# Attention, dense layer and routed experts on one core: dense-layer units moved by three slots, and five places for row sums

## The chip, the core and the metric

The kernel runs on one core of one Trainium2 chip. A core has five engines that run their own instruction streams and meet through semaphores: TensorE (PE in the profile; its weight loads are PEld), VectorE (DVE), ScalarE (ACT), GpSimd (POOL) and SyncE (SP), which here only starts transfers. The metric is the time of one execution on the device in microseconds; the median of three runs is given.

## The reference

Three layers follow one another. Only the shapes and what is computed are shown.

```
q, k, v: (4, 8, 576, 64)                      # batch, heads, positions, head dimension
scores = q @ k.T / 8                          # per head, 576 x 576
kth    = the 32nd largest score of each row
attn   = exp(score - row maximum) where score >= kth, else 0
attn   = attn / (row sum + 1e-9)
x      = attn @ v, heads side by side         # (2304, 512)

a = x @ w_a;  b = x @ w_b                     # w_a, w_b: (512, 1536)
y = (a * b) @ w_out                           # w_out: (1536, 512)

logits = y @ w_gate                           # 8 experts, each token goes to its best one
h      = relu(y[mask] @ w1[e])                # w1[e]: (512, 1024)
out[mask] = gate * (h @ w2[e])                # w2[e]: (1024, 512)
```

## The kernel before

**Halves and slots.** The 32 heads form 16 pairs. A pair's 2 x 576 rows of scores are cut into 9 tiles of 128 rows. Two pairs make one half: 18 tiles, one per slot. Halves 0 to 7 hold the attention; the program runs `half(g, ...)` on every engine for g = 0 to 10, with 3 to 6 as a hardware loop and the others written out. In slot s of half g an engine does its part for several tiles at once, each part some slots behind: TensorE makes the scores of tile s; ScalarE copies them out; VectorE finds the 32 largest of each row, for two tiles interleaved, by four MAX8 and three MATCH_REPLACE8 each; in slot s + 4 ScalarE and GpSimd turn the scores below the 32nd into zeros (`under`, `mask`) and ScalarE takes the exponential; in slot s + 5 TensorE transposes the result and ScalarE copies it; in slot s + 6 TensorE multiplies two tiles by the values; one or two slots later it spreads the reciprocals of the row sums, with which GpSimd scales the output into `xT`. In slots 3, 4, 5, 6 and 8 of each nine the queries and keys of the next pair are transposed.

**The dense layer** is woven into the same slots. Its 2304 tokens are cut into 8 chunks of 288. For one chunk there are three kinds of units. An `ab` unit (12 of them, f = 0 to 11) makes 128 columns of a and of b: 24 matmuls of 128 x 288 on TensorE (line 1061), two copies on ScalarE (lines 939 and 946), and the product a * b on GpSimd (line 562) into `hT`. A `y` unit is a share of the second product: 48 matmuls (output block d = 0 to 3 by f = 0 to 11; each stands as two instructions in the trace) at line 1073, and a copy on ScalarE when a d is complete (line 950). A `post` unit (3 of them) makes the gate's logits and turns 96 tokens for the store.

**Who does what when** is set by `mlp_schedule`, which fills a list of units for each of the 18 slots. Before the change the y units of chunk g - 3 stand in slots 0 to 7 (six matmul pairs per slot), and the ab units of chunk g - 2 in slots 8 to 17: two of them in slots 8 and 13, one in each other slot. The posts stand in slots 9, 11 and 13. On every engine a slot's dense units come after its attention work.

**The input of a chunk.** The ab units need x as two parts, `x_hi` (a rounding on ScalarE, line 968) and `x_lo` (the rest, on GpSimd, line 586). Both are made at the end of slot 7 (`LAG_X - 1`), after that slot's dense units. They are held once, so `x_hi` waits until the last ab unit of the chunk before is done. TensorE waits for `x_lo` ahead of its first ab unit.

**Three PSUM banks** (`mB`) go round over all uses in the order of the list (`bank_uses`); a use waits until the use three before has been copied out. **Weights of the second product** (`wo`) have two places, loaded by SyncE block by block, each once the block two before is done.

**Row sums** (`den`) and their reciprocals (`rec`) have two places. VectorE's add (line 678) waits for TensorE's use of the place two turns before, and ScalarE's exponential for the reciprocal two turns before.

**The end.** After the last ab unit VectorE splits the first expert's weights (lines 749 and 750), whose place overlaps the dense layer's; after the last post the tokens are sorted to experts and 25 tiles run through them.

Of the kernel before, what the change touches and what calls it, by code (L numbers as in the profile page):

```python
# [26 lines left out]
P = 128  # L27
# [8 lines left out]
Y_SLOTS = 8  # L36


def mlp_schedule(slots, n_ff, n_d, n_tok):
# [35 lines left out]
def program(nc, q, k, v, w_a, w_b, w_out, w_gate, w1, w2, out):  # L75
# [25 lines left out]
    USES = bank_uses(PLAN)  # L101
    GROUP_AT = [3, 4, 5, 6, 8]
# [11 lines left out]
    with ctx:  # L114
# [59 lines left out]
        den = sb1("den", [P, 2, 2])  # L174
        rec = sb1("rec", [P, 2, 2])
# [174 lines left out]

        def last_of(got):
# [3 lines left out]
        def mlp_units(s, ab, y):  # L355

            return [u for u in PLAN[s] if (ab if u[0] == "ab" else y)]

        def uses_of(g, kinds):

            order = [u for u in USES if u[0] in kinds]
            first = [u for u in order if u[0] in "ab"]
# [18 lines left out]
        def hidden_ready(eng, f, g):  # L381

            wait_use(eng, mlp_hidden, ("b",), ("b", f), g)
# [127 lines left out]
        def _(pool):  # L511
# [44 lines left out]
            def hidden(g, s):  # L556

                for unit in PLAN[s]:
# [6 lines left out]
            def half(g, att, carry, more, ab, y):  # L565
                for s in range(SLOTS):
# [14 lines left out]
                    if ab:  # L581
                        hidden(g, s)
# [73 lines left out]
        def _(dve):  # L656
# [11 lines left out]
            def sums(got):  # L668
# [4 lines left out]
                turn, slot = turn_no(hf, m), (turn_no(0, m) - 1) % 2  # L673
# [80 lines left out]
            made(dve, ("b", KF - 1), HALVES + 1)  # L754
# [91 lines left out]
        def _(act):  # L846
# [17 lines left out]
            def half(g, att, carry, more, ab, y):  # L864
                for s in range(SLOTS):
# [58 lines left out]
                    if gote:  # L924
                        hf, m, n = gote
                        turn, slot = turn_no(hf, m), (turn_no(0, m) - 1) % 2
# [8 lines left out]
                    for unit in mlp_units(s, ab, y):  # L935
                        kind, u = unit[0], unit[1]
                        if kind == "ab":
# [3 lines left out]

                            if u >= B_RING:
                                hidden_ready(act, u - B_RING, g)
                            elif y:
                                hidden_ready(act, KF - B_RING + u, g - 1)
# [326 lines left out]
```

## Time and profile before

| | |
|---|---|
| median of 3 runs | 1408.95 us (1408.93 to 1415.55) |
| the profiled execution | 1418.95 us, of which its span 1416.8 us |
| TensorE busy | 1248.7 us (88% of the span) |
| VectorE busy | 904.1 us (64%) |
| ScalarE busy | 714.6 us (50%) |
| GpSimd busy | 647.4 us (46%) |

The span is cut into 40 slices of some 35 us in the profile's page. TensorE is partly idle in the first slices (halves 0 and 1, where VectorE is busy throughout) and nearly always busy after; VectorE is busy up to the slice in which the attention ends, at about 886 us, and then has little to do until the experts.

A row of a timeline gives the start in us, the length in us, the engine, the line, the operation, output <- input, and in brackets the idle time of the engine ahead of it and what ended it. Matmuls overlap, so their cost is read from start to start.

### The profile page before, as it was taken

What the parts mean: (1) busy time and instruction counts of PE and PEld (TensorE: products, weight loads), DVE (VectorE), ACT (ScalarE), POOL (GpSimd) and SP (SyncE); (2) the same over time, 40 slices, a digit from 0 to 9 for tenths busy, and PEclk for the clock granted to TensorE, in tenths of its full rate; (3) what the DMA queues carried; (4) which work ended last, traced back from release to release, by engine and by line L of the source; (5) the groups of instructions that cost most, each with busy time, mean ns of one, the idle gap of its engine ahead of it and who ended that gap; (6) DMA issues with size and microseconds to landing.
All of it is one profiled execution on the core that took longest, in us unless ns stands there. A gap on an engine that the chain in (4) does not pass through costs nothing.

```text
span 1416.8 us, 26850 instructions
## 1 busy us (share of the span) xinstructions
PE 1248.7 (88%) x8576; PEld 1106.4 (78%) x8576; DVE 904.1 (64%) x2004; ACT 714.6 (50%) x1488; POOL 647.4 (46%) x616
## 2 busy tenths in 40 slices
PE   4656656999999999999999999898967999999898
PEld 3645545997988898898899898797956877777786
DVE  4999999989789878878879886000156034444400
ACT  3676666576566575566667666121211333333332
POOL 2555554454343453443444434121315477667633
PEclk9887787999999999999999999999986999999999
DMA  3121111111211202202201200206053244443100
GB/s 95 51 64 50 41 26 35 38 48 46 61 34 55 74 21 68 67 21 63 72 26 41 77 18 24 73 12 208 18 179 102 100 158 156 148 146 126 74 17 11
DMA packets 132567, 97.11 MB, mean 69 GB/s; under 512 B 61821, under 2 KB 115069, under 8 KB 132416
## 3 DMA queue, kind: packets, MB, share of 16 engines
q1 hardware_dynamic: 125728, 79.20, 18.5%
q0 software_dynamic: 4000, 11.28, 2.2%
q10 hardware_dynamic: 2688, 4.72, 1.1%
q8 instruction: 82, 1.34, 0.4%
q14 instruction: 69, 0.57, 0.1%
HBM read 85.74 MB, written 11.27 MB: 68 GB/s over the span
## 4 chain that ended last, share of the span: by engine, by line
PE 68%; issue 16%; DVE 6%; POOL 6%; ACT 3%; POOLq 1%; DMA 0%; SPq 0%; ACTq 0%; DVEq 0%
PE mB L1061 22%; PE mB L1073 13%; PE sB L1105 6%; PE oB L1128 5%; PE tB L1165 5%; PE mB L1207 4%; PE sB L1207 3%; PE sB L1212 3%; DVE work L714 2%; PE mB L1212 2%; POOL xg L610 2%; POOL x_lo L586 1%; POOL out_dram L616 1%; DVE top L702 1%; POOL xgT_lo L623 1%
## 5 line engine op out<-in xcount | busy, mean ns | idle before, releaser
L702 DVE MAX8 top<-work 128x8 f32<-128x576 f32 x432 | 305.3, 748 | 1.0
L540 POOL TENSOR_TENSOR score<-score,under 128x576 f32<-128x576 f32 x144 | 185.0, 1284 | 260.2 <-ACT under L889 259.8
L1061 PE MATMUL mB<-x_hi,w_hi 128*128 128x288 f32 x768 | 240.0, 312 | 25.8 <-POOL x_lo L586 25.8
L1061 PE MATMUL mB<-x_lo,w_hi 128*128 128x288 f32 x768 | 233.5, 304 | 0.0
L1061 PE MATMUL mB<-x_hi,w_lo 128*128 128x288 f32 x768 | 232.8, 303 | 0.0
L749 DVE CAST e_hi<-e_raw 128x4096 fp32r<-128x4096 f32 x16 | 47.2, 2948 | 284.9 <-PE mB L1061 134.5
L714 DVE MATCH_REPLACE8 work<-top,work 128x576 f32<-128x576 f32 x288 | 211.8, 743 | 0.0
L1073 PE MATMUL mB<-hT,wo 128*128 128x288 f32 x768 | 194.9, 407 | 1.0 <-ACT b_sb L946 1.0
L1061 PEld LDWEIGHTS mB<-x_hi,w_hi 128*128 128x128 f32 x768 | 151.2, 197 | 28.1 <-issue 15.9
L1073 PEld LDWEIGHTS mB<-hT,wo 128*128 128x128 f32 x768 | 142.1, 190 | 36.9 <-ACT b_sb L946 1.4
L562 POOL TENSOR_TENSOR hT<-hT,b_sb 128x288 f32<-128x288 f32 x96 | 78.6, 819 | 188.1 <-ACT b_sb L946 186.0
L1165 PE MATMUL tB<-ident,score 128*128 128x128 f32 x720 | 116.3, 295 | 45.0 <-ACT score L931 41.9
L1061 PEld LDWEIGHTS mB<-x_lo,w_hi 128*128 128x128 f32 x768 | 151.4, 197 | 0.0
L1061 PEld LDWEIGHTS mB<-x_hi,w_lo 128*128 128x128 f32 x768 | 151.1, 197 | 0.0
L702 DVE MAX8 top<-score 128x8 f32<-128x576 f32 x144 | 105.1, 756 | 59.1 <-ACT score L874 56.5
L1128 PE MATMUL oB<-pT,vsb 128*64 128x128 f32 (+1 forms) x1600 | 111.4, 292 | 32.9 <-ACT pT L904 17.0
L889 ACT ACTIVATE under<-score,edge 128x576 bf16<-128x576 f32 x144 | 112.0, 778 | 47.4 <-DVE edge L711 47.4
L1165 PEld LDWEIGHTS tB<-ident,score 128*128 128x128 f32 x720 | 85.0, 148 | 64.8 <-ACT score L931 34.2
L1128 PEld LDWEIGHTS oB<-pT,vsb 128*64 128x64 f32 x1600 | 91.7, 151 | 49.0 <-ACT pT L904 27.3
L931 ACT ACTIVATE score<-score,negm 128x576 f32<-128x576 f32 x144 | 112.8, 783 | 33.6 <-POOL score L540 33.1
L874 ACT COPY score<-sB 128x576 f32<-128x576 f32 x144 | 91.5, 636 | 73.4 <-PE sB L1105 67.3
L904 ACT COPY pT<-tB 128x640 f32<-128x640 f32 x144 | 98.9, 687 | 55.8 <-PE tB L1165 43.1
(140 smaller groups left out, 2488.7 us busy)
## 6 DMA issues: line engine op xcount, KB each, us to landing
e_raw<-in_moe_w_dram SPq DMA_DIRECT2D x16, 2048.0 KB, 11.6
wo<-in_moe_w_out_dram SPq DMA_DIRECT2D x32, 768.0 KB, 4.4
rows_dram<-yrow ACTq DMA_DIRECT2D x24, 192.0 KB, 2.0
qraw<-in_q_dram SPq DMA_DIRECT2D x32, 128.0 KB, 2.3
kraw<-in_k_dram SPq DMA_DIRECT2D x32, 128.0 KB, 2.5
vsb<-in_v_dram SPq DMA_DIRECT2D x32, 128.0 KB, 2.5
hT<-in_moe_w_a_dram SPq DMA_DIRECT2D x16, 192.0 KB, 3.8
hT<-in_moe_w_b_dram SPq DMA_DIRECT2D x16, 192.0 KB, 2.8
```

Of the source, the lines that this page charges most:

```text
L540: pool.tensor_tensor(score[:, m % RING, 0:S], score[:, m % RING, 0:S], under[:, m % 2, :], ALU.subtract).then_inc(masked, 1)
L702: ins = dve.max(best8, src)
L714: dve.match_replace(work[:, u, :], best8, src, GONE).then_inc(steps, 1)
L874: act.copy(score[:, m % RING, 0:S].rearrange("p (a c) -> p a c", a=2), sB[:, :, 0:CH]).then_inc(scores_copied, 1)
L889: act.activation(under[:, m % 2, :], score[:, m % RING, 0:S], ACT.Relu, bias=edge[:, m % RING:m % RING + 1], scale=-STEEP).then_inc(under_ ...
L904: act.copy(pT[:, m % 2, :], tB[:, 0:KT * P]).then_inc(p_copied, 1)
L931: act.activation(score[:, m % RING, 0:S], score[:, m % RING, 0:S], ACT.Exp, bias=negm[:, m % RING:m % RING + 1], scale=SCALE, accum_out=de ...
L1061: ins = pe.matmul(bank[:, 0:CH], ww[:, w, kk, at], x[:, kk, :], start=n == 0, stop=n == 3 * KD - 1)
L1073: ins = pe.matmul(bank[:, 0:CH], wo[:, d % 2, f, :], hT[:, f, :], start=f == 0, stop=f == KF - 1)
L1128: ins = pe.matmul(oB[d, out_at:out_at + (REST if mixed else P)], vsb[:, jj, i, d], at, start=i == 0, stop=i == KT - 1)
L1165: ins = pe.transpose(tB[:, i * P:(i + 1) * P], score[:, m % RING, i * P:(i + 1) * P], ident[:, :])
L1207: pe.matmul(bank, hi[:, f * P:(f + 1) * P], w[:, ds(at + c * 512 + f * stride, 512)], start=f == 0 and n == 0, stop=False)
```

## The change

`mlp_schedule` fills the slots otherwise. Nine ab units (f = 0 to 8) stand in slots 9 to 17, one per slot; the last three (f = 9, 10, 11) in slots 0, 1 and 2 of the next half. The y units stand in slots 3 to 8, eight matmul pairs per slot. The posts keep slots 9, 11 and 13. `x_hi` and `x_lo` keep slot 7. Since a chunk's ab units now lie in two halves, the counts that engines wait for are taken with `young(u)` (f below 9: this half's chunk; other units: the chunk before). Half 2 now has nine ab units, and half 10 three in front of its y units. `den` and `rec` get five places, and the two waits look five turns back.

```diff
-Y_SLOTS = 8
+Y_FROM, AB_FROM = 3, 9
+TURNS = 5
...
     plan = [[] for _ in range(slots)]
-    y_slots = Y_SLOTS
+    late = slots - AB_FROM
+    for f in range(late, n_ff):
+        plan[(f - late) * Y_FROM // (n_ff - late)].append(("ab", f))
     work = [(d, f) for d in range(n_d) for f in range(n_ff)]
+    y_slots = AB_FROM - Y_FROM
     for s in range(y_slots):
         share = work[len(work) * s // y_slots:len(work) * (s + 1) // y_slots]
...
-                plan[s].append(("y", d, fs[0], fs[-1] + 1))
-    for f in range(n_ff):
-        plan[y_slots + f * (slots - y_slots) // n_ff].append(("ab", f))
+                plan[Y_FROM + s].append(("y", d, fs[0], fs[-1] + 1))
+    for f in range(late):
+        plan[AB_FROM + f].append(("ab", f))
     for t in range(n_tok):
-        plan[y_slots + 1 + 2 * t].append(("post", t))
+        plan[AB_FROM + 2 * t].append(("post", t))
...
-        den = sb1("den", [P, 2, 2])
-        rec = sb1("rec", [P, 2, 2])
+        den = sb1("den", [P, TURNS, 2])
+        rec = sb1("rec", [P, TURNS, 2])
...
+        def young(u):
+
+            return u[0] in ("ab", "a", "b") and u[1] < NEXT
...
-                if not (isinstance(hf, int) and turn_no(hf, m) <= 2):
-                    dve.wait_ge(rec_spread, turn - 2)
+                if not (isinstance(hf, int) and turn <= TURNS):
+                    dve.wait_ge(rec_spread, turn - TURNS)
...
-            made(dve, ("b", KF - 1), HALVES + 1)
+            made(dve, ("b", KF - 1), HALVES + 2)
...
-                        if not (isinstance(hf, int) and turn <= 2):
-                            act.wait_ge(rec_ready, turn - 2)
+                        if not (isinstance(hf, int) and turn <= TURNS):
+                            act.wait_ge(rec_ready, turn - TURNS)
...
                         if not (isinstance(g, int) and g == 2):
-                            made(act, ("b", KF - 1), g - 1)
+                            made(act, ("b", KF - 1), g)
```

TensorE's order in the loop, slot 8 before the change: the transposes of the attention, three transposes of the next queries, and then the first ab unit behind its wait for `x_lo`.

```order
L1165 MATMUL tB<-ident,score 128x128 [waits p_copied,exp_done]
L1165 MATMUL tB<-ident,score 128x128 x4
L1017 MATMUL tB<-ident,qraw 128x128 x3
L371 REGISTER_ALU [waits x_low]
L1061 MATMUL mB<-x_hi,w_hi 128x288 [waits mlp_act]
L1061 MATMUL mB<-x_lo,w_hi 128x288
L1061 MATMUL mB<-x_hi,w_lo 128x288
```

The same place after the change: behind the three transposes stand eight matmuls of the second product, and then slot 9's scores begin.

```order
L1179 MATMUL tB<-ident,score 128x128 [waits p_copied,exp_done]
L1179 MATMUL tB<-ident,score 128x128 x4
L1031 MATMUL tB<-ident,qraw 128x128 x3
L1087 MATMUL mB<-hT,wo 128x288 x8
L1115 REGISTER_ALU [waits qk_low]
L1119 MATMUL sB<-k_hi,q_hi 128x288 [waits scores_copied]
L1119 MATMUL sB<-k_lo,q_hi 128x288
L1119 MATMUL sB<-k_hi,q_lo 128x288
```

And slot 9 after the change, from the product with the values (line 1142 is line 1128 of before) to the wait for `x_lo` (the register instruction at line 384) and the first ab unit.

```order
L1142 MATMUL oB<-pT,vsb 64x128 [waits o_copied,p_copied]
L1142 MATMUL oB<-pT,vsb 64x128 x9
L1155 REGISTER_ALU
L1159 MATMUL oB<-ident,rec 64x128 [waits rec_ready]
L1159 MATMUL oB<-ident,rec 64x128
L1170 REGISTER_ALU
L1179 MATMUL tB<-ident,score 128x128 [waits p_copied,exp_done,qk_copied]
L1179 MATMUL tB<-ident,score 128x128 x4
L384 REGISTER_ALU [waits x_low]
L1075 MATMUL mB<-x_hi,w_hi 128x288 [waits mlp_act]
```

The wait for `x_lo` has moved behind eight matmuls of the second product and behind the attention work of slot 9.

ScalarE's order in the loop around the rounding of x, before: it follows the copy of the fourth y block, which ends with slot 7.

```order
L950 COPY yT<-mB 128x288 [waits mlp_done]
L965 ISA
L371 ISA [waits x_copied]
L968 REGISTER_ALU [waits mlp_done]
L968 REGISTER_ALU
L968 ISA
L968 COPY x_hi<-xT 128x1152
```

After the change the order reads alike, but the copy is that of the third y block (line 964), which TensorE completes in the middle of slot 7, and the fourth is copied at the end of slot 8.

```order
L964 COPY yT<-mB 128x288 [waits mlp_done]
L979 ISA
L982 REGISTER_ALU [waits mlp_done,x_copied]
L982 REGISTER_ALU
L982 ISA
L982 COPY x_hi<-xT 128x1152
```

Behind that copy TensorE still has twelve matmul pairs of the fourth y block to do, four of them in slot 7.

## Rows read from the trace of the kernel before

**Rows 1.** The page: busy time of TensorE, and the chain's shares by engine.

```profile
PE 1248.7 (88%) x8576; PEld 1106.4 (78%) x8576; DVE 904.1 (64%) x2004; ACT 714.6 (50%) x1488; POOL 647.4 (46%) x616
PE 68%; issue 16%; DVE 6%; POOL 6%; ACT 3%; POOLq 1%; DMA 0%; SPq 0%; ACTq 0%; DVEq 0%
```

**Rows 2.** Stretches: length; PE, PEld, DVE, ACT, POOL busy; TensorE clock; DMA share; GB/s.

```profile
343.00:457.30 114.30, 109.62 (x880) 100.47 (x878) 96.33 (x233) 72.72 (x164) 50.05 (x59) 0.97 0.19 50
457.30:571.30 114.00, 108.64 (x882) 99.51 (x880) 96.84 (x240) 72.78 (x164) 50.09 (x59) 0.99 0.19 51
```

**Rows 3.** TensorE's waits, 302 to 984 us: total us, times, longest.

```profile
PE mB L1061 <- POOL x_lo L586: 23.1, 7, 4.2
PE sB L1105 <- POOL q_lo L525: 5.2, 3, 1.9
```

**Rows 4.** Timeline of ScalarE, TensorE, GpSimd around slot 8 of half 5.

```profile
461.47 0.40 ACT L950 COPY yT<-mB 128x288 f32<-128x288 f32 x1 [1.28 <-PE mB L1073]
461.88 1.16 ACT L968 CAST x_hi<-xT 128x1152 fp32r x1
...
462.60 0.49 PE L1017 MATMUL tB<-ident,qraw 128*128 128x128 f32 x3
...
463.35 2.62 POOL L586 TENSOR_TENSOR x_lo<-xT,x_hi 128x1152 fp32r<-128x1152 f32 x1 [4.07 <-ACT x_hi L968]
...
466.10 0.40 PE L1061 MATMUL mB<-x_hi,w_hi 128*128 128x288 f32 x1 [3.01 <-POOL x_lo L586]
467.25 0.78 ACT L931 ACTIVATE score<-score,negm 128x576 f32<-128x576 f32 x1 [0.99 <-POOL score L540]
```

**Rows 5.** Stretches of 7 us from each chunk's first ab matmul (halves 2 to 9).

```profile
242.70:249.70 7.00, 6.99 (x34) 7.00 (x34) 6.97 (x19) 3.13 (x10) 3.72 (x6) 0.60 0.71 182
351.60:358.60 7.00, 6.95 (x32) 6.95 (x33) 5.32 (x12) 1.88 (x5) 3.51 (x6) 0.57 0.69 177
466.10:473.10 7.00, 7.00 (x41) 7.00 (x42) 5.26 (x12) 2.23 (x6) 4.01 (x6) 0.76 0.68 185
580.00:587.00 7.00, 6.91 (x31) 6.92 (x32) 5.33 (x12) 1.89 (x6) 3.48 (x6) 0.55 0.71 191
696.00:703.00 7.00, 6.96 (x43) 6.97 (x43) 5.29 (x12) 2.27 (x6) 4.05 (x6) 0.79 0.67 183
806.50:813.50 7.00, 6.94 (x52) 6.94 (x53) 2.70 (x6) 2.78 (x9) 4.15 (x7) 1.00 0.01 2
904.60:911.60 7.00, 6.96 (x32) 6.96 (x33) 0.00 (x0) 0.80 (x2) 0.36 (x1) 0.58 0.01 2
977.30:984.30 7.00, 6.91 (x35) 6.91 (x36) 0.00 (x0) 0.80 (x2) 0.82 (x2) 0.65 0.78 294
```

**Rows 6.** The chain of waits and TensorE's timeline: one ab unit; two slots with y.

```profile
375.68 3.20 PE mB L1061 x24
...
561.81 3.08 PE L1073 MATMUL mB<-hT,wo 128*128 128x288 f32 x12
564.51 0.51 PE L1105 MATMUL sB<-k_hi,q_hi 128*128 128x288 f32 x1
```

**Rows 7.** TensorE's timeline of half 2: slot 7, slot 8, and slot 0 of half 3.

```profile
236.00 1.33 PE L1165 MATMUL tB<-ident,score 128*128 128x128 f32 x5
...
242.71 0.58 PE L1061 MATMUL mB<-x_hi,w_hi 128*128 128x288 f32 x1 [2.74 <-POOL x_lo L586]
...
304.31 0.30 PE L1105 MATMUL sB<-k_hi,q_hi 128*128 128x288 f32 x1
```

**Rows 8.** VectorE's timeline: the first MAX8 of two successive pairs of tiles.

```profile
550.42 1.42 DVE L702 MAX8 top<-score 128x8 f32<-128x576 f32 x2
...
561.05 1.42 DVE L702 MAX8 top<-score 128x8 f32<-128x576 f32 x2
```

**Rows 9.** A stretch behind the third return of the loop.

```profile
648.00:660.00 12.00, 12.00 (x78) 9.98 (x78) 8.17 (x22) 6.22 (x13) 3.45 (x4) 0.87 0.12 28
```

**Rows 10.** The page's DMA issues: KB each, median us to landing.

```profile
wo<-in_moe_w_out_dram SPq DMA_DIRECT2D x32, 768.0 KB, 4.4
```

More of the change, by code:

```diff
@@ L101, in program @@
     USES = bank_uses(PLAN)
+    NEXT = SLOTS - AB_FROM
     GROUP_AT = [3, 4, 5, 6, 8]
@@ L349, in spread_at, with turn_slot @@
             return None
+        def turn_slot(m):
+            return (turn_no(0, m) - 1) % TURNS
         def last_of(got):
@@ L355, in mlp_units @@
         def mlp_units(s, ab, y):
-            return [u for u in PLAN[s] if (ab if u[0] == "ab" else y)]
+            return [u for u in PLAN[s] if (ab if young(u) else y)]
+        def young(u):
+            return u[0] in ("ab", "a", "b") and u[1] < NEXT
         def uses_of(g, kinds):
             order = [u for u in USES if u[0] in kinds]
-            first = [u for u in order if u[0] in "ab"]
+            first = [u for u in order if young(u)]
             if isinstance(g, int) and g == 2:
@@ L379, in copied, with hidden_ready @@
             wait_use(eng, mlp_act, ("a", "b", "y", "rows", "logits"), use, g)
-        def hidden_ready(eng, f, g):
-            wait_use(eng, mlp_hidden, ("b",), ("b", f), g)
+        def hidden_ready(eng, f, chunk):
+            wait_use(eng, mlp_hidden, ("b",), ("b", f), chunk + (2 if f < NEXT else 3))
         def bank_of(use):
@@ L554, in scale_x, with hidden @@
                                    ALU.mult).then_inc(x_copied, 1)
-            def hidden(g, s):
-                for unit in PLAN[s]:
+            def hidden(g, units):
+                for unit in units:
                     if unit[0] == "ab":
@@ L580, in half @@
                     scale_x(spread_at(g, s, att, carry))
-                    if ab:
-                        hidden(g, s)
+                    hidden(g, mlp_units(s, ab, y))
                     if s == LAG_X - 1 and ab:
@@ L672, in sums @@
                 hf, m, n = got
-                turn, slot = turn_no(hf, m), (turn_no(0, m) - 1) % 2
+                turn = turn_no(hf, m)
+                slot = turn_slot(m)
                 heads = 1 if m % TILES == TILES - 1 else 2
                 dve.wait_ge(exp_done, n + 1)
-                if not (isinstance(hf, int) and turn_no(hf, m) <= 2):
-                    dve.wait_ge(rec_spread, turn - 2)
+                if not (isinstance(hf, int) and turn <= TURNS):
+                    dve.wait_ge(rec_spread, turn - TURNS)
                 dve.tensor_scalar(rec[:, slot, 0:heads], den[:, slot, 0:heads], 1e-9, None, ALU.add
@@ L925, in half @@
                         hf, m, n = gote
-                        turn, slot = turn_no(hf, m), (turn_no(0, m) - 1) % 2
+                        turn, slot = turn_no(hf, m), turn_slot(m)
                         act.wait_ge(masked, n + 1)
-                        if not (isinstance(hf, int) and turn <= 2):
-                            act.wait_ge(rec_ready, turn - 2)
+                        if not (isinstance(hf, int) and turn <= TURNS):
+                            act.wait_ge(rec_ready, turn - TURNS)
                         a = 0 if TILE[m % TILES][0] is None else TILE[m % TILES][0]
@@ L940, in half @@
                             made(act, ("b", u), g)
+                            chunk = g - 2 if young(unit) else g - 3
                             if u >= B_RING:
-                                hidden_ready(act, u - B_RING, g)
+                                hidden_ready(act, u - B_RING, chunk)
                             elif y:
-                                hidden_ready(act, KF - B_RING + u, g - 1)
+                                hidden_ready(act, KF - B_RING + u, chunk - 1)
                             act.copy(b_sb[:, u % B_RING, :], mB[:, bank_of(("b", u)), 0:CH]).then_inc(mlp_act, 1)
@@ L1037, in mlp_bank @@
                         continue
-                    if isinstance(half_of, int) and half_of == 2 and before[0] not in "ab":
+                    if isinstance(half_of, int) and half_of == 2 and not young(before):
                         continue
-                    if isinstance(half_of, int) and half_of == HALVES + 2 and before[0] in "ab":
+                    if isinstance(half_of, int) and half_of == HALVES + 2 and young(before):
                         continue
@@ L1071, in mlp_unit @@
                         if d == 0:
-                            hidden_ready(pe, f, g - 1)
+                            hidden_ready(pe, f, g - 3)
                         ins = pe.matmul(bank[:, 0:CH], wo[:, d % 2, f, :], hT[:, f, :],
@@ L1143, in half @@
                             cols = slice(a * REST, (a + 1) * REST) if mixed else slice(0, P)
-                            of = rec[:, slot, 0 if mixed else a:1 if mixed else a + 1]
+                            of = rec[:, turn_slot(m), 0 if mixed else a:1 if mixed else a + 1]
                             ins = pe.matmul(oB[a * D:(a + 1) * D, at:at + (REST if mixed else P)],
```

## The prediction

> **What bounds the kernel now.** I read the page first, then the waits of TensorE, then stretches of the span, then timelines around the places the diff touches. The page shows TensorE busy for 88% of the span and most of the chain [rows 1]. The stretches say it more sharply: a steady half (slot 7 to slot 7) lasts 114 us, TensorE is busy 109 of it, VectorE only 97 [rows 2]. So from slot 8 of half 2 (243 us) to the end of the dense layer the time is TensorE's own work plus its rests, and VectorE has some 17 us of slack per half. The reader is to see in the waits that between 302 and 984 us TensorE rests for hardly anything but `x_lo`: 7 times, 23.1 us; the other entry is three rests of 5.2 us in all at slot 0 [rows 3]. These three stand where the hardware loop returns and none where it is entered or left, so I take them as the loop's price; the change leaves them.
>
> The timeline shows how the `x_lo` wait comes about [rows 4]. The fourth y block is copied at 461.47, `x_hi` follows at 461.88, `x_lo` at 463.35 and takes 2.62 us, and TensorE, through with its attention work at about 463, starts at 466.10 after 3.01 us of rest. Behind the rest the clock is down. In 7 us of ab matmuls at a granted clock of 1.00 there are 52; behind six of the other seven rests there are 31 to 43, at 0.55 to 0.79 (half 2 is the eighth, 34) [rows 5].
>
> **What the change removes.** The wait for `x_lo` moves from slot 8 to slot 9. `x_hi` now starts when the third y block is copied. Call its start T. By rows 4 `x_lo` ends at T + 4.1 (461.88 to 465.97). TensorE finished the third block 0.5 us before T, and has until its first ab unit: four matmul pairs in slot 7, the attention of slot 8, eight pairs, the attention of slot 9. A y matmul pair costs (564.51 - 561.81) / 6 = 0.45 us [rows 6], so twelve are 5.4; two slots' attention cost about 2.3 each (worked out below). That is T + 9.5, later than x_lo by 5 us. In the halves without attention (8 and 9) twelve pairs alone give T + 4.9 against T + 4.1: hidden, barely. So I cost all seven waits of halves 3 to 9 at zero afterwards.
> - Rests: 23.1 us [rows 3].
> - Clock behind them: (52 - n) matmuls at 7 / 52 = 0.135 us, with n = 32, 41, 31, 43, 52, 32, 35 for halves 3 to 9 [rows 5]: 98 matmuls, 13.2 us. The Trainium skill, "TensorE: Matmul & The Clock Gate", section "What's actually happening", says that the throttled state is the default and activity lifts it; by that rule no rest means no fall, and the sum keeps this term. The other reading is among the rivals.
>
> **What it moves.** (a) Half 2 starts its ab units one slot later, and has nine. Until slot 8 the pace there is VectorE's, 10.6 us per two slots [rows 8]. Slot 7's transposes stand at 236.00 and the first ab unit at 242.71 [rows 7]. Slot 9's transposes come two slots after slot 7's, at about 246.6, and the first ab unit at 247.2. Before: from 242.71 to 304.31, 61.6 us for 12 units of 3.2 (38.4) [rows 6], 9 slots of attention, and 18 slow matmuls (2.4 us) [rows 5]; so a slot's attention is (61.6 - 38.4 - 2.4) / 9 = 2.3 us. After: 9 units (28.8), 8 slots (18.4), the slow start again (2.4, since TensorE still idles before it): 247.2 + 49.6 = 296.8 instead of 304.3. That is 7.5 us earlier. (b) The three units that are missing there, 9.6 us, are done in half 10. Every half between has twelve as before. Net +2.1 us.
>
> (c) Eight instead of six y pairs per slot: a slot takes 2.3 + 3.6 = 5.9 us; a slot with one ab unit 5.5; both above VectorE's 5.3 [rows 8]. So TensorE bounds every slot evenly, and its total of matmuls is unchanged: 0. Slots 8 and 13 lose their second unit; what VectorE waits less there is off the path, with its 17 us of slack per half: 0.
>
> (d) Slot 8's exponential, which stands behind `x_lo` and the mask, starts at T + 5.4 and ends about T + 6.3 [rows 4]; TensorE's transposes of slot 9 wait for it. TensorE gets there after 5.4 of y, slot 8's 2.3 and most of slot 9's: about T + 9, so 2 to 3 us of cover. If it were gone, each of the five attention halves would pay up to its old rest of 3 us. Cost taken: 0; bound: 15 us plus the clock.
>
> (e) SyncE: the third y block's weights are asked for when block 0 is done, now in slot 4 instead of slot 1. Behind that wait stand loads of values and of the next queries and keys, which wait for slot 8's transposes anyway. Block 2 starts some 10 us after block 0 ends; a load lands in 4.4 us [rows 10]. 0.
>
> (f) Banks: f = 9 takes the bank that f = 8's b has just left, as block 0 of y did behind f = 11. With attention between them it is covered; without it, the same place of the round waits as before. 0.
>
> (g) Five places for sums: VectorE waits less for TensorE's spreading. VectorE is not the bound. 0.
>
> (h) The end: VectorE's split of the first expert still waits for the last ab unit of the last chunk, and the same y and post units follow it. 0.
>
> **Sum,** against the profiled execution: 1416.8 - 23.1 - 13.2 + 2.1 = 1382.6 us of span; with the 2.15 us around it, 1384.8 instead of 1418.95, that is 34.2 us less. The profiled execution is 10 us longer than the median of the runs. The rests are lengths of ScalarE's and GpSimd's instructions and should be the same there, so I take the 34 us from the median: 1408.95 - 34 = 1375 us.
>
> **Rivals.**
> 1. *The rests go, the clock falls anyway.* The gain is 23.1 - 2.1 = 21 us: 1388. For it: one of the three loop rests of under 2 us is followed by a clock of 0.87 in 12 us [rows 9], which costs 12 x 0.13 = 1.6 us; three per run would be 4.7. Half 7's rest of 2.6 us left the clock at 1.00 [rows 5], so how it falls is not fixed. Against it: between the rests the rows stay near 1.00. The same skill page, section "A second HAM failure mode: psum-queue depth-cycling", tells of a matmul stream whose short rests between groups make the clock swing; that rule would speak for this rival, and rows 2 show hardly any such swing (0.97 and 0.99 over a half that has the known slow stretch in it).
> 2. *The wait moves to the exponential of slot 9* (d). Halves 3 to 7 keep rests (23.1 less the two of 4.2 in halves 8 and 9, so 5 x 2.9) and slow clock: 5 x 2.9 + (20 + 11 + 21 + 9 + 0) x 0.135 = 14.5 + 8.2 = 22.7 us; the gain is 11.5: 1397. For it: ScalarE and GpSimd are in order, and x_lo stands ahead of the mask. Against: the cover of 2 to 3 us counted above.
> 3. *VectorE becomes the bound.* Its floor is 9 pairs of tiles x 10.6 = 96 us per half, and the forecast for a half is 114 less 3.0 and 1.9 = 109. For it to bind, waits for exponentials would have to add over 13 us; before, all its idle time is 17. If it did at 112 us: 5 x 3 less gain, 1390.
> 4. *Slower.* A TensorE that never rests draws the clock down under the load of long stretches. A matmul at the lower level takes twice as long, so with the rests gone the gain of 34 is used up once TensorE spends 68 us more at that level (besides the known slow stretches), about a tenth of 243 to 984 us; at 90 us the kernel is 11 us slower: 1420. For it: only that no row of before shows so long a stretch without a rest. Against: halves that are 95% busy run at 0.97 and 0.99 with the slow stretch behind their rest counted in [rows 2, 5].
>
> **How the numbers follow.** The forecast (all waits gone, clock kept) has 70%; rival 1 12%; rivals 2 and 3 together 12%; slower 3%; the last 3% are small mixtures around no change. What a measurement of this kernel can tell from no change is about 0.5%, 7 us. Faster 0.94, same 0.03, slower 0.03. The forecast's own range is 1367 to 1385 (half 2's shift by 4 us either way, the clock term by its spread). The whole range reaches to rivals 1 and 3: 1364 to 1393.
>
> **What would show it.** In the profile after: no row of `x_lo` among TensorE's waits in halves 3 to 9, and a granted clock of 1.00 in the 7 us behind each chunk's first ab unit except half 2's; a half of about 109 us; half 3 starting near 297 us; half 10 longer by three units; VectorE idle some 13 us per half. A wait of the transposes (line 1179) on the exponential once per half would show rival 2. The forecast is wrong if the halves stay at 114 us, or if TensorE's busy time, not its idle time, moves.

## Result and profile after

The changed kernel takes 1370.26 us (median of 4 runs, 1368.72 to 1376.31) against 1409.38 us before (1408.93 to 1415.55): ratio 0.973, 95% interval 0.970 to 0.976, so 39 us less where 34 were forecast. Its profiled execution took 1369.34 us with a span of 1367.3 us, 49.5 us less than the span before. Some six of those 49.5 us are not the work that was moved, as the next section shows.

The page of the profile after, TensorE's busy time and clock, and the chain:

```profile
PE 1228.0 (90%) x8576; PEld 1089.1 (80%) x8576; DVE 909.2 (66%) x2004; ACT 712.9 (52%) x1488; POOL 647.1 (47%) x616
...
PEclk9777787999999999999999999999977999999999
...
PE 71%; issue 16%; DVE 7%; POOL 3%; ACT 2%; POOLq 0%; DMA 0%; SPq 0%; ACTq 0%; DVEq 0%
```

TensorE is busy 20.7 us less with the same 8576 matmuls [rows 1], and idle 28.8 us less. Of the 20.7 us, 18.0 lie ahead of the experts (893.4 against 875.5 us), and there the granted clock from the first ab unit to the last rose from 0.97 to 1.00. So most of it is clock. `x_lo`, eight times 2.6 us of the chain before, is nowhere in the chain after; that is about half of what GpSimd's share of the chain lost.

The same halves after, from one x_lo to the next (length; busy times; clock; DMA share; GB/s):

```profile
340.50:448.50 108.00, 106.63 (x880) 97.88 (x879) 97.97 (x246) 72.51 (x163) 50.19 (x60) 1.00 0.20 53
448.50:556.60 108.10, 106.65 (x881) 97.91 (x880) 97.02 (x237) 72.51 (x163) 50.19 (x60) 1.00 0.20 53
```

Against [rows 2]: 108 us instead of 114, clock 1.00 instead of 0.97 and 0.99, VectorE's work nearly unchanged, so that it is idle 10 to 11 us per half. TensorE's waits from 236 us to the end of the dense layer, after:

```profile
PE sB L1119 <- POOL q_lo L538: 4.2, 3, 1.4
PE oB L1142 <- ACT pT L917: 1.3, 1, 1.3
PE mB L1075 <- ACT b_sb L960: 1.0, 2, 0.5
PE tB L1179 <- issue: 0.8, 1, 0.8
PE sB L1119 <- ACT score L887: 0.5, 1, 0.5
```

The entry for `x_lo` [rows 3] is gone, the loop's three rests remain, and no wait on the exponential has taken its place. The waits for `pT` and `score` and the one put down to `issue` stand ahead of 245 us, at the start of half 2. Here is the timeline after around slots 7 to 9 of a steady half (compare [rows 4]):

```profile
554.72 0.40 ACT L964 COPY yT<-mB 128x288 f32<-128x288 f32 x1 [0.31 <-PE mB L1087]
555.11 1.15 ACT L982 CAST x_hi<-xT 128x1152 fp32r x1
556.56 2.66 POOL L598 TENSOR_TENSOR x_lo<-xT,x_hi 128x1152 fp32r<-128x1152 f32 x1 [3.05 <-ACT x_hi L982]
...
558.12 4.05 PE L1087 MATMUL mB<-hT,wo 128*128 128x288 f32 x16
...
561.48 0.19 ACT L944 ACTIVATION_READ_ACCUMULATOR score<-score,negm 128x1 f32 x1
...
564.34 0.77 PE L1179 MATMUL tB<-ident,score 128*128 128x128 f32 x5
...
564.87 0.38 PE L1075 MATMUL mB<-x_hi,w_hi 128*128 128x288 f32 x1
```

`x_lo` ends at 559.22 and the first ab unit starts at 564.87: 5.6 us to spare, forecast 5. The exponential of slot 8 ends at 561.67 and the transposes that need it start at 564.34: 2.7 us to spare, forecast 2 to 3. Behind the first ab matmuls the clock is at its upper level, in half 2 too:

```profile
245.70:252.70 7.00, 7.00 (x56) 7.00 (x55) 6.95 (x15) 3.46 (x8) 3.31 (x6) 1.00 0.79 227
453.60:460.60 7.00, 7.00 (x70) 6.56 (x68) 6.84 (x17) 4.00 (x9) 3.20 (x6) 1.00 0.76 211
```

The counts are above 52 because other, shorter matmuls lie in these stretches; the clock is what answers to [rows 5]. Half 2's start, and slot 0 of half 3 (compare [rows 7]):

```profile
244.97 0.74 PE L1179 MATMUL tB<-ident,score 128*128 128x128 f32 x5 [0.85 <-issue]
245.46 0.38 PE L1075 MATMUL mB<-x_hi,w_hi 128*128 128x288 f32 x1
...
292.17 0.30 PE L1119 MATMUL sB<-k_hi,q_hi 128*128 128x288 f32 x1
```

### The profile page after: what moved, and what is told of

It is laid out like the page before. It is cut to its first block, busy times and chain, and to the rows that moved or that the text cites. A ratio compares the mean times of both kernels' runs of the same rounds, so it can differ in the third digit from the quotient of the medians.

```text
span 1367.3 us, 26842 instructions
## 1 busy us (share of the span) xinstructions
PE 1228.0 (90%) x8576; PEld 1089.1 (80%) x8576; DVE 909.2 (66%) x2004; ACT 712.9 (52%) x1488; POOL 647.1 (47%) x616
## 4 chain that ended last, share of the span: by engine, by line
PE 71%; issue 16%; DVE 7%; POOL 3%; ACT 2%; POOLq 0%; DMA 0%; SPq 0%; ACTq 0%; DVEq 0%
PE mB L1075 22%; PE mB L1087 14%; PE sB L1119 6%; PE oB L1142 5%; PE tB L1179 5%; PE mB L1221 4%; PE sB L1221 4%; PE sB L1226 3%; DVE work L727 3%; PE mB L1226 2%; POOL xg L622 2%; DVE top L715 1%; PE tB L1031 1%; PE mB L1095 1%; PE tB L1256 1%
## 5 line engine op out<-in xcount | busy, mean ns | idle before, releaser
L1075 PE MATMUL mB<-x_hi,w_hi 128*128 128x288 f32 x768 | 233.6, 304 | 1.0 <-ACT b_sb L960 1.0
L1075 PE MATMUL mB<-x_lo,w_hi 128*128 128x288 f32 x768 | 226.6, 295 | 0.0
L1075 PE MATMUL mB<-x_hi,w_lo 128*128 128x288 f32 x768 | 226.3, 295 | 0.0
L1075 PEld LDWEIGHTS mB<-x_hi,w_hi 128*128 128x128 f32 x768 | 144.2, 188 | 1.6 <-ACT b_sb L960 1.4
L1075 PEld LDWEIGHTS mB<-x_lo,w_hi 128*128 128x128 f32 x768 | 144.5, 188 | 0.1
L1075 PEld LDWEIGHTS mB<-x_hi,w_lo 128*128 128x128 f32 x768 | 144.5, 188 | 0.0
L1142 PE MATMUL oB<-pT,vsb 128*64 128x128 f32 (+1 forms) x1600 | 107.9, 286 | 31.8 <-ACT pT L917 16.5
L1142 PEld LDWEIGHTS oB<-pT,vsb 128*64 128x64 f32 x1600 | 88.7, 148 | 47.2 <-issue 25.1
```

The source lines that it names most:

```text
L1075: ins = pe.matmul(bank[:, 0:CH], ww[:, w, kk, at], x[:, kk, :], start=n == 0, stop=n == 3 * KD - 1)
L1142: ins = pe.matmul(oB[d, out_at:out_at + (REST if mixed else P)], vsb[:, jj, i, d], at, start=i == 0, stop=i == KT - 1)
```

## Two stretches to compare kernels by

The whole time of a run mixes the dense stretch with the experts, which no kernel here changes. So for each profile I also give when VectorE begins to split the first expert's weights, which it does as soon as the last ab unit is done ("dense"), and the time from its rounding of the eighth expert's weights to the end ("last expert"). Both come from the one profiled execution of each kernel. The ratio is against executions of the kernel before in the same batch, whose medians were 1409.4 us in the batch of the result, 1410.4 for e1 to e4, 1413.3 for e5 to e8 and 1411.9 for e9 to e12. Medians of different batches can therefore differ by some 3 to 4 us without a cause in the kernels.

| kernel | median us | ratio to before (95%) | dense, us | last expert, us |
|---|---|---|---|---|
| before | 1409.4 | | 1021.5 | 100.8 |
| changed | 1370.3 | 0.970 to 0.976 | 978.1 | 94.5 |
| e1 five places alone | 1412.0 | 0.997 to 1.003 | 1021.7 | 100.9 |
| e2 moved units alone | 1370.9 | 0.966 to 0.977 | 979.3 | 94.8 |
| e3 before, x in slot 6 | 1385.4 | 0.976 to 0.985 | 986.0 | 100.9 |
| e4 before, TensorE kept busy in the wait | 1407.1 | 0.993 to 1.000 | 1016.6 | 94.4 |
| e5 changed, x in slot 8 | 1398.0 | 0.985 to 0.994 | 1007.6 | 93.4 |
| e6 moved by two slots, x in slot 6 | 1375.4 | 0.967 to 0.978 | 981.4 | 100.9 |
| e7 as e4, written-out halves only | 1413.3 | 0.998 to 1.002 | 1022.6 | 94.9 |
| e8 changed, loop written out | 1365.5 | 0.962 to 0.971 | 973.4 | 92.4 |
| e9 before, loop written out | 1396.8 | 0.986 to 0.994 | 1000.3 | 94.4 |
| e10 as e4, loop written out | 1394.3 | 0.985 to 0.991 | 995.7 | 100.9 |
| e11 as e3, loop written out | 1370.0 | 0.967 to 0.973 | 976.9 | 94.2 |
| e12 as e8, y in four slots | 1380.7 | 0.975 to 0.981 | 989.2 | 92.7 |

The last expert takes either about 101 or 92 to 95 us, in kernels of both plans. The profile of before has the long one and that after the short one: 6 us of the 49.5 between the profiles are this. The dense stretch accounts for the other 43.4. What lies between the two stretches took 294.0 to 297.8 us over all the profiles (294.5 before, 294.7 after).

## Experiments

The theory: the gain is TensorE's rests ahead of `x_lo` and the slow clock behind them. Rivals: the even load of one unit per slot, and the five places for row sums.

**One part alone.** e1 is the kernel before with `TURNS = 5` and places, waits and index as in the change; e2 is the changed kernel with:

```diff
-TURNS = 5
+TURNS = 2
```

> The kernel before with five places for row sums and reciprocals and nothing else. My theory (the gain is TensorE's rests ahead of x_lo and the slow clock behind them): VectorE and ScalarE wait less for the places, but they are not the bound, so 1409 us within 3. Rival (the places free VectorE and with it the transposes): 5 us or more below 1409.

> The changed kernel with two places as before, so the moved units alone. My theory: 1370 us within 3. Rival (the places carry a part): between 1375 and 1400.

Measured: 1412.0 and 1370.9 us, and the dense stretch within 1.2 us of the kernel each was made from. The five places do nothing that can be measured; the moved units are the whole gain.

**The wait hidden in another way.** e3 is the kernel before with x made one slot earlier:

```diff
-LAG_EXP, LAG_REC, LAG_TURN, LAG_V, LAG_X = 4, 4, 5, 6, 8
+LAG_EXP, LAG_REC, LAG_TURN, LAG_V, LAG_X = 4, 4, 5, 6, 7
```

> The kernel before with all its units where they were (two ab units in slots 8 and 13, six y pairs per slot), but x_hi and x_lo made at the end of slot 6 instead of slot 7. My theory: the wait for x_lo is hidden by the slot-7 work, the clock stays up, and the time is 1370 us within 4, since nothing else in the move matters. Rival (the even load, one unit per slot, gives the gain): the rests go but the doubled slots still cost, so about 1385 to 1400, with rests of TensorE on the exponential or the scores behind slots 8 and 13.

Measured 1385.4 us. The theory's 1370 was missed, and the number lies at the lower edge of the rival's range, but not with the rests behind the doubled slots that the rival needs. TensorE's waits of e3 between 300 and 986 us:

```profile
PE sB L1105 <- POOL q_lo L525: 5.1, 3, 1.9
PE tB L1165 <- ACT score L931: 3.1, 2, 1.5
PE tB L1165 <- issue: 1.1, 2, 0.7
```

No `x_lo`, and nothing behind slots 8 and 13. The transposes wait for the exponential in two halves: in every second half `x_hi` waits in slot 6 for GpSimd's last piece of `xT`, and the mask stands behind `x_lo`. And the loop's rests are 2.0 us longer than in the changed kernel (5.1 + 1.1 against 4.2).

The expectations of e11 and e12 below name a further cost: 0.2 us for each slot with y units, of which this plan has eight and the changed one six. It was read from the first two scores after an ab unit and after y units, here in the changed kernel:

```profile
309.02 0.30 PE L1119 MATMUL sB<-k_hi,q_hi 128*128 128x288 f32 x1
309.15 0.29 PE L1119 MATMUL sB<-k_lo,q_hi 128*128 128x288 f32 x1
...
314.25 0.51 PE L1119 MATMUL sB<-k_hi,q_hi 128*128 128x288 f32 x1
314.60 0.30 PE L1119 MATMUL sB<-k_lo,q_hi 128*128 128x288 f32 x1
```

It is 0.13 us from start to start after an ab unit and 0.35 after y units. But a slot with an ab unit has a longer step too, from the transposes to the first ab matmul (0.22 us in e3, at 678.46):

```profile
678.21 0.49 PE L1017 MATMUL tB<-ident,qraw 128*128 128x128 f32 x3
678.46 0.38 PE L1061 MATMUL mB<-x_hi,w_hi 128*128 128x288 f32 x1
678.68 0.30 PE L1061 MATMUL mB<-x_lo,w_hi 128*128 128x288 f32 x1
```

Whether the plans differ in total is seen where neither kernel rests and the loop does not return, from the first ab matmul of half 6 to that of half 7, in e3 and in the changed kernel:

```profile
678.46:784.86 106.40, 106.40 (x882) 97.87 (x880) 94.54 (x238) 72.40 (x164) 49.99 (x59) 1.00 0.22 61
672.83:779.20 106.37, 106.37 (x882) 97.85 (x879) 97.09 (x237) 72.42 (x163) 50.12 (x60) 1.00 0.21 59
```

106.4 us in both, with TensorE busy throughout: neither the two more slots with y units nor the two doubled slots cost anything there. So the 7.9 us between the dense stretches have another source. The three loop halves are 6.3 us longer, of which 3.1 + 2.0 are the rests above; the other 1.6 us come with half 2, where the transposes wait 3.3 us for the exponential and the clock is at 0.72 in the 7 us behind the first ab matmul. The other 7 us of the distance in medians is largely the last expert, long in e3.

**The distance that matters.** e5 puts the rest back into the changed plan, with x at the end of slot 8 (`LAG_X = 9`), one slot ahead of the first ab unit:

> The changed kernel with x_hi and x_lo made at the end of slot 8 instead of slot 7, one slot ahead of the first ab unit as in the kernel before. Theory (what counts is how much of TensorE's work lies between the last y block's copy and the first ab unit): the wait returns. x_lo then ends 4.2 us after the fourth y block; slot 9's attention covers about 2.9 of it, so a rest of 1.5 us in the five attention halves and 4.2 in the two last, 16 us, and with slow clock behind them up to 12 more: 1386 to 1398 us. Rival (the new plan is faster for the even load, wherever x_lo stands): within 4 us of 1370.

Measured 1398.0 us, at the upper edge: 28 us above the changed kernel in medians, 24 if each is taken against its own batch, and 29.5 in the dense stretch. The even load alone is worth little: with the rests back most of the gain is gone. Its waits (300 to 1008 us), the first ab matmul of half 5, and 7 us from there:

```profile
PE mB L1075 <- POOL x_lo L598: 16.7, 7, 4.2
```

```profile
577.02 0.39 PE L1075 MATMUL mB<-x_hi,w_hi 128*128 128x288 f32 x1 [1.71 <-POOL x_lo L598]
```

```profile
577.00:584.00 7.00, 6.98 (x57) 6.98 (x58) 6.92 (x16) 3.36 (x8) 2.36 (x3) 1.00 0.65 195
891.80:898.80 7.00, 7.00 (x45) 7.00 (x46) 0.00 (x0) 1.54 (x4) 0.81 (x1) 0.76 0.01 2
```

The rests are 1.7 and 4.2 us, as worked out from the chain of copies (1.5 and 4.2). Half 2, ahead of this window, has one of 3.4 us. Behind the short ones the clock stayed up but once (0.76, in half 6); behind the long ones, in halves 8 and 9, it was down, and in half 2 too (0.69).

**Two slots instead of three**, with the same distance between x and the first ab unit: `Y_FROM, AB_FROM = 2, 8` and `LAG_X = 7`.

> The changed plan shifted by two slots instead of three (ab in slots 8 to 17 and 0 to 1, y in 2 to 7), one unit per slot, with x_hi and x_lo made in slot 6. The distance from x_lo to the first ab unit is that of the changed kernel, and half 10 has one ab unit less (3.2 us). In slot 6 of every second half x_hi also waits for GpSimd's last xT piece, which cost the kernel with x early 1.5 us of TensorE each in two halves. Theory: 1370 - 3 + 3, so 1370 us within 3. Rival (slots 7 to 9 matter for something else): more than 5 away.

Measured 1375.4 us: missed, and by its number just inside what the rival said (more than 5 away). Two of its four runs are at 1372, two at 1379, and its profile has the long last expert, 6.4 us more than the changed kernel's. In the dense stretch it is 3.3 us behind. Half 3 starts 4.6 us later with one more ab unit done (3.2 us), so 1.4 us are lost at the start, where TensorE waits 2.6 us for the exponential and the clock is 0.67 from 241 to 248 us. The other 1.9 us come later, 1.4 of them in the loop halves, whose rests are 0.6 us longer. The waits on the exponential that e3 had in the loop are not there, though the expectation counted them. No sign that the third slot matters for itself, but no run separates it from the start of half 2.

**Is the slow clock worth what was put on it?** e4 leaves every wait in the kernel before and gives TensorE idle matmuls in it:

```diff
+                        filled = mlp_bank(("a", 0), g)
+                        for _ in range(FILL):
+                            pe.matmul(filled[:, 0:P], ident[:, :], ident[:, :], start=True, stop=True)
                         pe.wait_ge(x_low, g - 2 + 1)
```

> The kernel before with 12 idle matmuls of the identity (24 instructions of about 0.11 us, 2.6 us) ahead of each wait for x_lo, into the bank that the first ab unit then overwrites. The wait stays as long, only TensorE is busy in it. Theory that activity holds the clock: the rests stay on the path but the slow stretches behind them go, so 13 us less, about 1395 us, granted clock 1.00 behind each x_lo. Rival (the clock falls at these places whatever TensorE does): 1409 us, or above if the idle matmuls overrun the wait.

Measured 1407.1 us, ratio 0.996, so the time is nearer to the rival's 1409 than to the 1395 forecast. The clock did what the theory says, at all eight places (1.00 over 7 us), but the time did not follow. Stretches of e4: behind the first return of the loop (two), and behind the x_lo waits of halves 5 and 7 (two).

```profile
412.60:419.00 6.40, 4.75 (x34) 4.02 (x35) 4.32 (x11) 1.31 (x2) 2.33 (x3) 0.68 0.18 40
419.00:426.00 7.00, 7.00 (x32) 5.66 (x31) 1.89 (x6) 3.31 (x7) 0.64 (x2) 0.81 0.00 1
...
581.00:588.00 7.00, 6.85 (x51) 6.86 (x52) 5.45 (x13) 2.50 (x8) 4.25 (x7) 1.00 0.60 149
697.10:704.10 7.00, 6.96 (x52) 6.97 (x53) 5.34 (x13) 2.49 (x8) 4.14 (x6) 1.00 0.57 148
```

Behind `x_lo` the 52 matmuls are back [rows 5]. Outside the loop, from one `x_lo` to the next and from the last one to the last ab unit, the stretches that begin in halves 2, 6, 7, 8 and 9 are shorter by 2.6, 1.4, 0, 2.5 and 2.2 us, 8.7 in all; the slow matmuls of [rows 5] for these places give (18 + 9 + 0 + 20 + 17) x 0.135 = 8.6. But the two first halves of the loop got 2.1 and 2.4 us longer and the third no shorter, with new rests and a slow clock where the loop returns. The longer loop body seemed to be the reason; the test was with idle matmuls only in the written-out halves (`FILL if isinstance(g, int) else 0`).

> The kernel before with the 12 idle matmuls only in the halves that are written out (2, 7, 8, 9), not in the loop body. In the kernel with them everywhere the clock stayed at 1.00 behind every x_lo, the written-out halves got 8.7 us shorter in all, and the loop halves did not, because the longer loop body brought rests and slow clock at its return. Theory (activity holds the clock, the rest of the loss was the return): 8.7 us less than before, 1401 us; halves 3 to 6 as in the kernel before. Rival (nothing net, the gain was chance): 1409.

Measured 1413.3 us: missed, and so was its reason. TensorE's waits of e7, 300 to 1023 us:

```profile
PE mB L1065 <- POOL x_lo L587: 15.2, 6, 3.0
PE oB L1132 <- issue: 7.5, 3, 2.5
PE sB L1109 <- POOL q_lo L526: 4.8, 3, 1.7
```

The loop body is that of the kernel before, instruction for instruction, but the code ahead of it is longer by the idle matmuls of half 2, and now each return has a second rest of 2.5 us in the middle of the products with the values, where the profile names nothing that is waited for. The three loop halves together are 8.3 us longer and eat the gain outside. Up to the end of the loop e7 changes nothing but those idle matmuls, so the return's price seems to depend on where the loop's code lies. The Trainium skill, "Runtime: NRT & Kernel Launch", section "Instruction fetch mechanics", says that a taken branch whose target lies outside the stretch being held must fetch it before going on. The rests at the return fit that rule; no run here shows the fetch itself, and for the second rest, which stands 3.9 us behind the return, the cause stays open.

**Without the loop.** e8 is the changed kernel, e9 the kernel before, with halves 3 to 6 written out:

```diff
-            with eng.Fori(3, HALVES - 1) as g:
-                body(g, att=True, carry=True, more=True, ab=True, y=True)
+            for g in range(3, HALVES - 1):
+                body(g, att=True, carry=True, more=True, ab=True, y=True)
```

> The changed kernel with halves 3 to 6 written out on the four compute engines instead of a loop. Theory: the three rests at slot 0 (4.2 us in all) belong to the loop's return and go, with the first matmuls behind them at half speed: about 5 us less, 1365 us. Rival (they are waits for q_lo, as the profile names them): same 1370 us and the rests stay.

> The kernel before with halves 3 to 6 written out. No engine returns in a loop, so this is the base for the next kernel. Theory: the three rests at slot 0 (5.2 us) and the one slow stretch behind them (1.6) go; the seven rests at x_lo and their slow clock stay: about 1403 us (the kernel before is 1409 to 1413).

e8: 1365.5 us, as expected, every rest at slot 0 gone and all its runs (1364.5 to 1367.2) below all those of the changed kernel. The profile had named `q_lo` as what those rests wait for; it was the return. Its steady halves are 106.4 us instead of 108.0. e8 is the fastest kernel of the study. e9: 1396.8 us, 13 to 15 below the kernel before where 7 were expected. Its stretches show why: behind the first ab matmul of halves 2 to 5, then of half 8, and one half.

```profile
242.60:249.60 7.00, 7.00 (x53) 7.00 (x54) 6.97 (x19) 3.85 (x12) 4.00 (x6) 1.00 0.76 192
348.60:355.60 7.00, 7.00 (x52) 7.00 (x53) 5.25 (x12) 2.82 (x8) 4.08 (x6) 1.00 0.70 182
...
885.10:892.10 7.00, 6.92 (x40) 6.92 (x41) 0.00 (x0) 1.11 (x3) 0.83 (x2) 0.76 0.01 2
...
345.90:455.10 109.20, 106.62 (x879) 97.90 (x878) 96.48 (x238) 72.88 (x164) 50.09 (x59) 1.00 0.19 52
```

Without the loop the rests at `x_lo` in halves 3 to 7 are 2.6 us (before, 3.0 in halves 3 to 6), and behind four of these five the clock stayed up, as it did behind the 2.7 us of half 2; behind those of 4.2 us it fell as before, though less deep. Why the rests are shorter without the loop no run shows. So a steady half is 109.3 us, where the loop's was 114.

**The idle matmuls again, on that base** (e10), and **the early x again** (e11):

> The kernel before, written out, with the 12 idle matmuls ahead of each wait for x_lo. Theory (activity holds the clock; the earlier two filler kernels lost their gain at the loop's return): all slow stretches behind x_lo go and nothing comes in, so 12 to 15 us less than the written-out kernel before, about 1389 us, with clock 1.00 from 240 us to the end of the dense layer. Rival (the slow clock costs nothing net): within 4 us of the written-out kernel before.

> The kernel before, written out, with x_hi and x_lo made in slot 6: old plan with its two doubled slots, no rest ahead of x_lo, no loop return. What stays of its distance to the changed plan written out (1365.5 us): transposes that wait 1.5 us for the exponential in two halves, and two more slots with y units per half, whose change to the scores costs 0.2 us each. Theory: 1371 us within 3. Rival (the doubled slots cost by themselves): 1378 or more.

e10: 1394.3 us, 2.5 less than e9, which by the number is the rival's (within 4 us), and which the spread of e9's runs (1392.4 to 1401.2) would hide; 4.5 less in the dense stretch. The 12 to 15 were wrong, since they assumed slow stretches that e9 does not have. Halves 3 to 6 are 109.3 us with and without the idle matmuls; where e9's clock was down (behind the x_lo of halves 7, 8 and 9) e10 is shorter by 1.5 us each, and there the clock is back:

```profile
885.00:892.00 7.00, 7.00 (x54) 7.00 (x54) 0.00 (x0) 1.64 (x5) 1.60 (x2) 1.00 0.00 0
```

This speaks for the mechanism in both directions: with TensorE active in the wait the clock stayed up behind all eight waits, in e4 and in e10, and where it had stayed up anyway, activity bought nothing. The penalty for a rest is real but not fixed.

e11: 1370.0 us, as expected to within a microsecond. The old plan with its doubled slots, rid of the rest and of the loop, is 4.5 us behind e8 (3.5 in the dense stretch). That the number came out as expected is luck in part, since the 3 us put on the y units are not there: halves without a rest take 106.4 us in both kernels. The 3.5 us are two halves of 107.4 us, with a rest of 0.8 us on the exponential in each, and the same 3.3 us of waiting in half 2 as in e3. Nothing is left for the doubled slots.

**An uneven load on purpose** (e12): e8 with `Y_FROM = 5`, so twelve matmul pairs in each of slots 5 to 8, and slots 2 and 4 without a dense unit.

> The changed kernel, written out, with the y units in slots 5 to 8 (twelve matmul pairs each) and the last three ab units in slots 0, 1 and 3; slots 2 and 4 have no dense unit. A deliberately uneven load. Theory (TensorE's total is what counts, and scores in VectorE's reach run some slots ahead): the same as the even plan or up to 3 us less for two changes fewer per half, 1363 to 1366 us. Rival (the even load matters): 1370 or more, with VectorE or TensorE waiting around slots 2 and 4.

Measured 1380.7 us, 15 above e8: the 1363 to 1366 was missed and the rival was right. TensorE's waits of e12, 236 to 990 us:

```profile
PE tB L1179 <- ACT score L944: 8.6, 7, 1.9
PE oB L1142 <- ACT ox L935: 6.5, 6, 1.6
```

Where they stand, in the timeline of e12 in one half:

```profile
417.90 0.77 PE L1179 MATMUL tB<-ident,score 128*128 128x128 f32 x5 [1.02 <-ACT score L944]
...
427.00 0.80 PE L1142 MATMUL oB<-pT,vsb 128*64 128x64 f32 x20 [0.96 <-ACT ox L935]
```

These are 15.1 us of new rests against 15.9 us of dense stretch, and no gain for two changes fewer per half. TensorE reaches a tile's transposes before its exponential (a rest of 1.02 us), and the product with the values before `ox` is copied (0.96 us). So evenness does matter in one direction: a slot that is too short for TensorE lets it run up against the chain of search, mask and exponential, and that time is not won back; a slot that is too long is harmless while that chain has slack, as e11 shows.

## Why the prediction held, point by point

**What bounds the kernel, and what is removed: right.** All seven waits for `x_lo` are gone, with the spare time forecast, and so is the eighth. The clock is at its upper level (1.00) from the first ab unit, at 245 us, to the last. VectorE is idle 10 to 11 us per half, forecast 13. e5 brings most of the rests back (20.1 of 25.8 us) and with them 24 to 28 of the 39 us.

**(a) Half 2: right in kind, 4.6 us too small.** Half 3 starts at 292.2 us, forecast 296.8, before 304.3. The first ab unit came at 245.5 and not at 247.2, and the term of 2.4 us for a slow start was wrong: I had kept it because TensorE still idles there, but the attention work of slots 8 and 9 now runs directly into the first ab unit, at clock 1.00.

**(b) Three units in half 10, (d) the exponential, (e) SyncE's loads, (g) five places, (h) the end: right,** as far as the profile shows: no wait of these kinds is new behind half 2's start. For (g) e1 is the test. For (d) e3 shows the same mechanism where the cover is missing: 1.5 us. **(f) Banks** were put at nothing and cost 0.5 us, one wait of TensorE on `b_sb` more than before.

**(c) The y units at eight per slot, costed at 0: right.** A half without rests takes 106.4 us with the units of either plan (e3, e8, e11).

**The loop's rests, taken as unchanged:** they fell from 5.2 to 4.2 us, and the slow stretch behind the third return [rows 9] did not come; 2.6 us that the forecast had not counted. In e2, whose plan is the same, they are 4.9 us, so part of this is chance.

**The rests themselves: mis-sized by 2.0 us.** A rest of 3.0 us is counted from the modelled end of the transposes. Where there is none, the first ab matmul starts 0.24 us before that end, as the rows of e3 at 678.21 and 678.46 show (0.38 us in halves 8 and 9), so each rest was worth that much more.

**The sum.** For the dense stretch the terms give 34.2 us and the trace 43.4: 12.1 up to half 3 (forecast 7.5), 18.8 in the three loop halves to slot 0 of half 6 (forecast 16.0), 12.4 from there to the last ab unit (forecast 10.7). The misses named above, 4.6, 2.6 and 2.0 less 0.5, are 8.7 of the 9.2 us. The medians differ by 39.1. The step from the profile to the median, "the same there", was the weakest: the profiled execution of before lies at the upper end of its runs (1418.95 us; over the batches they reached from 1404.6 to 1419.9), with the long last expert (6.3 us more than after), and since the clock's fall behind a rest varies, its slow stretches need not be those of the median. How much of the 4 us between 43.4 and 39.1 is either is open, and so is how much of the 39.1 is last expert. The mechanism was right, but that 34 came as near to 39 as it did is luck in part: the terms were 9 us short of what the profiles show, and the base they were taken from was not the median's.

**The rivals.** That the clock falls anyway did not happen in the changed kernel; that the wait moves to the exponential, that VectorE binds and that long activity draws the clock down did not either. But what rival 1 said, that the fall of the clock is not fixed, came out in e9. Compared without the loop, the change is worth 31 us (1396.8 to 1365.5), not 39. The other 8 us are there only with the loop, where the kernel before has longer rests at `x_lo`, a clock that falls behind more of them, and longer rests at the return.

## To carry to other kernels

Where an operand is made by a chain over two other engines, count the bound engine's own work between the event that starts the chain and the first use, and move work in there until it covers the chain; where the work comes from hardly matters, but no slot may become so short that the engine runs into another chain. A rest of the matmul engine can cost its length and up to nearly as much again in clock, so rests that look small are the first thing to remove. When two versions of a kernel with a hardware loop differ by a few microseconds, look at the rests where the loop returns before believing any other reason. And before a cost is put on a detail seen in two rows, compare a whole stretch in which nothing else happens: the 0.2 us of the y units were real in the rows and nothing in the half.

## What the runs showed of the hardware

**Who starts first holds the other.** The two lengths of the last expert come from VectorE and GpSimd meeting. Before, VectorE's rounding of the eighth expert's weights starts at 1315.97 (2.29 us long), 0.13 us ahead of a subtraction on GpSimd:

```profile
1315.97 2.29 DVE L749 CAST e_hi<-e_raw 128x4096 fp32r<-128x4096 f32 x1 [16.11 <-DMA e_raw<-in_moe_w_dram]
...
1316.10 4.42 POOL L640 TENSOR_TENSOR h2T_lo<-h2T,h2T_hi 128x1024 fp32r<-128x1024 f32 x1 [5.45 <-ACT h2T L999]
1320.68 6.57 POOL L616 DMA_INDIRECT out_dram<-y,to_row  x1 [0.17 <-issue]
```

After, GpSimd's is first, by 0.46 us, and VectorE is held:

```profile
1272.30 2.39 POOL L652 TENSOR_TENSOR h2T_lo<-h2T,h2T_hi 128x1024 fp32r<-128x1024 f32 x1 [5.45 <-ACT h2T L1013]
1274.85 2.90 POOL L628 DMA_INDIRECT out_dram<-y,to_row  x1 [0.16 <-issue]
```

```profile
1272.76 4.08 DVE L762 CAST e_hi<-e_raw 128x4096 fp32r<-128x4096 f32 x1 [16.91 <-DMA e_raw<-in_moe_w_dram]
```

The one that comes second is held until the other is done, here 4.1 and 4.4 us instead of 2.3 and 2.4. All 14 profiles sort by it: where VectorE's rounding starts first (five, by 0.1 to 0.4 us) the stage takes 101 us, where the subtraction starts first (nine, by 0.1 to 2.6 us) 92 to 95 us. Why GpSimd's delay lengthens the stage and VectorE's does not was not tested; in the rows before, GpSimd's next store is issued in 6.57 us instead of 2.90 as well. The Trainium skill, "SBUF — State Buffer", section "Who interferes with whom", says that VectorE and GpSimd share a pair of ports that one of them holds for a whole instruction. The rows agree. A fraction of a microsecond decides it, so a few microseconds between kernels can come from here.

**A return of the loop** cost TensorE 1.3 to 1.9 us of rest, and up to 4.2 (1.7 + 2.5 in e7) with the same loop body behind more code.

**The clock behind a rest.** In the kernel before, the four rests of 3.0 us were each followed by a clock of 0.55 to 0.79 over 7 us, the one of 2.7 us (half 2) by 0.60, and the one of 2.6 us (half 7) by 1.00. In e7 one rest of 3.0 us was followed by 1.00 and three by 0.76; in e9 five of six rests of 2.6 to 2.7 us by 1.00; in e5 four of five of 1.4 to 1.7 us by 1.00. Rests of 4.2 us were followed by 0.58 to 0.78 wherever they occurred. So rests of one length came out both ways, and no run here shows what decides it.

**From one kind of matmul to the other.** From the second product's matmuls to the scores', the first matmul takes 0.35 us to the next one's start instead of 0.13, and from the transposes to the ab matmuls 0.22. Since each slot has one such step whichever units it holds, moving units between slots did not change TensorE's total (106.4 us per half).
